# Extra TensorE matmuls at both ends of the attention stage of an attention, dense and expert kernel

## What was changed

TensorE gets matmuls of the 128x128 bf16 identity with itself, whose results nobody reads. 26 of them are issued when five of the steps on GpSimd are done (the first identity is then ready), ahead of the wait for all eleven, into a PSUM bank that is not yet in use. 20 follow the scores of the first pair of units. 10 follow each of the last two slots of the last batch and each of the first four slots behind it, and 16 stand at the end of TensorE's program of this stage, into a bank of scores that has been read. Nothing else differs.

```diff
@@ -42,6 +42,7 @@
 IN_FLIGHT = 2
+WARM_START, WARM_SCORES, WARM_TAIL, WARM_END = 26, 20, 10, 16
 PIECE_PAIRS, TILE_PAIR = (10, 13), 11
@@ -379,9 +380,21 @@
                     transposes(b, j - LAG_T)
                 if run(LAG_PV) and j % 2 == 0:
                     attend(b, j - LAG_PV)
-
+                if b == 0 and j == 0:
+                    keep_warm(WARM_SCORES, ps_o2[1])
+                if b == B and j < MAX_LAG - 1 or b == B - 1 and j >= UNITS - 2:
+                    keep_warm(WARM_TAIL, ps_s4[0])
+
+            def keep_warm(n, bank):
+
+                for _ in range(n):
+                    nc.tensor.matmul(bank[:, 0:P], identb[:], identb[:], start=True, stop=True)
+
+            pe.wait_ge(s_const, 5)
+            keep_warm(WARM_START, ps_o2[1])
             pe.wait_ge(s_const, 11)
             stream(slot)
+            keep_warm(WARM_END, ps_s4[0])
```

## The program it belongs to

```python
def _attn_ref(q, k, v):                       # q, k, v: (4, 8, 576, 64), float32
    scores = np.matmul(q, k.transpose(0, 1, 3, 2)) / np.sqrt(D)
    # heads 0..3: 0 <= rel < 32;  heads 4..7: rel >= 0 and same position modulo 32
    scores = np.where(masks[None], scores, -1e9)
    attn = np.exp(scores - scores.max(-1, keepdims=True))
    attn = attn / (attn.sum(-1, keepdims=True) + 1e-9)
    return np.matmul(attn, v)

def reference(q, k, v, w_in, w_out, w_gate, w1, w2):
    x = _attn_ref(q, k, v).transpose(0, 2, 1, 3).reshape(2304, 512)
    h = x @ w_in                              # (2304, 2048)
    x = (h * np.cos(h)) @ w_out               # (2304, 512)
    return _moe2_ref(x, w_gate, w1, w2)       # 8 experts, 288 tokens each, 512 -> 1024 -> 512
```

## Baseline

| | before |
|---|---|
| time, median of 3 runs | 857.02 us (853.08 to 857.18) |
| profiled execution | 854.69 us, span 852.8 us |
| mean granted TensorE clock | 0.968 |
| TensorE matmul busy | 783.4 us (92%), 5900 instructions |
| VectorE busy | 587.0 us (69%) |
| ScalarE busy | 454.0 us (53%) |
| GpSimd busy | 209.8 us (25%) |

### One profiled run, no edit

How to read it: one execution, slowest core, us unless ns; L and a number is a source line. 1 busy time by engine, 2 the same in 40 slices (tenths; PEclk the granted TensorE clock), 3 DMA queues, 4 the chain that set the end, 5 groups by cost and what they waited for, 6 DMA issues and landing times. The chain is left out here.

```text
span 852.8 us, 16295 instructions
## 1 busy us (share of the span) xinstructions
PE 783.4 (92%) x5900; PEld 709.7 (83%) x5900; DVE 587.0 (69%) x1488; ACT 454.0 (53%) x1057; POOL 209.8 (25%) x258
## 2 busy tenths in 40 slices
PE   6888889999999999999999999625999999999995
PEld 4666678989989999988998999524999999989995
DVE  4999949768786785776878667577886786763211
ACT  4999957555555654545555555103264363363451
POOL 5652202422341151341234111001111211211211
PEclk9999979999999999999999999856999999999999
DMA  5897723555565546656555452128697897987960
GB/s 212 276 299 242 237 85 125 197 204 190 199 195 213 185 174 223 222 171 232 188 199 201 169 178 105 62 91 324 235 339 260 303 329 248 326 307 245 349 226 28
DMA packets 73864, 183.21 MB, mean 215 GB/s; under 512 B 7056, under 2 KB 26000, under 8 KB 73792
## 3 DMA queue, kind: packets, MB, share of 16 engines
q1 hardware_dynamic: 49648, 96.19, 32.1%
q0 software_dynamic: 24000, 85.73, 29.7%
q10 hardware_dynamic: 144, 0.31, 0.1%
HBM read 134.50 MB, written 47.71 MB: 214 GB/s over the span
## 5 line engine op out<-in xcount | busy, mean ns | idle before, releaser
L803 ACT ACTIVATE d_angle<-d_angle 128x384 f32<-128x384 f32 x96 | 50.4, 525 | 154.9 <-DVE d_angle L731 154.9
L667 PE MATMUL d_x<-k_w_hi,d_gh 128*128 128x512 f32 x288 | 114.5, 397 | 0.3 <-DVE d_gl L741 0.3
L669 PE MATMUL d_x<-k_w_lo,d_gh 128*128 128x512 f32 x288 | 114.3, 397 | 0.0
L668 PE MATMUL d_x<-k_w_hi,d_gl 128*128 128x512 f32 x288 | 113.6, 395 | 0.0
L727 DVE TENSOR_SCALAR d_turns<-d_h 128x384 int32<-128x384 f32 x96 | 53.2, 555 | 70.5 <-PE d_h L650 70.5
L603 POOL DMA_DIRECT2D w_low<-k_raw x64 | 36.5, 571 | 265.1 <-DVE k_raw L771 265.1
L741 DVE TENSOR_TENSOR d_gl<-d_angle,d_gh 128x384 fp32r<-128x384 f32 x96 | 68.5, 714 | 31.6 <-ACT d_gh L812 28.2
L1431 ACT ACTIVATE k_w_hi<-k_raw 128x1024 fp32r<-128x1024 f32 x64 | 67.4, 1053 | 34.1 <-DMA k_raw<-in_w 34.1
L650 PE MATMUL d_h<-k_xh,k_w_hi 128*128 128x384 f32 x384 | 83.8, 340 | 1.7 <-PEq L139 1.7
L650 PE MATMUL d_h<-k_xh,k_w_lo 128*128 128x384 f32 x384 | 83.4, 339 | 0.0
L650 PE MATMUL d_h<-k_xl,k_w_hi 128*128 128x384 f32 x384 | 83.3, 339 | 0.0
(11 more groups left out here) (196 smaller groups left out, 1724.5 us busy)
## 6 DMA issues: line engine op xcount, KB each, us to landing
k_raw<-in_w POOLq DMA_DIRECT2D x64, 512.0 KB, 5.0
w_low<-k_raw POOLq DMA_DIRECT2D x64, 512.0 KB, 3.0
k_raw<-in_w SPq DMA_DIRECT2D x64, 512.0 KB, 6.4
k_w_lo<-w_low SPq DMA_DIRECT2D x64, 512.0 KB, 7.7
a_v<-in_vW SPq DMA_DIRECT2D x16, 384.0 KB, 6.7
a_q<-in_qT SPq DMA_DIRECT2D x16, 288.0 KB, 3.4
x<-k_plain SPq DMA_DIRECT2D x16, 288.0 KB, 6.0
x_rows<-d_xs SPq DMA_DIRECT2D x18, 256.0 KB, 2.1
```

Of the source, the lines that this page charges most:

```text
L667: nc.tensor.matmul(ps_x[m][:], gh[f % GR][:, g], wh[1][:, w], start=f == 0, stop=False)
L668: nc.tensor.matmul(ps_x[m][:], gl[f % GR][:, g], wh[1][:, w], start=False, stop=False)
L669: last = nc.tensor.matmul(ps_x[m][:], gh[f % GR][:, g], wl[1][:, w], start=False, stop=f == FC - 1)
```

## Timing with the edit

The kernel now needs 0.51% less time.

The changed kernel took 851.15 us (median of 5 runs, 849.76 to 852.59), the kernel before 855.48 us beside it (median of 5, 853.08 to 857.18): a ratio of 0.9949 with a 95% interval of 0.9933 to 0.9965, some 4.4 us. Run a second time unaltered, against 18 runs of the kernel before, it gave 0.9955 (0.9940 to 0.9969), some 3.8 us. Both intervals are clear of 1, and both include a gain of 0.5%.

The account below looks back on a forecast made before the run. It took VectorE and ScalarE to bound the steady attention and TensorE the dense stage, with TensorE at half speed early in both. 2.9 + 2.1 = 5.0 us off 857.0 gave 852.0 us, range 848.0 to 856.0.

Parts of the forecast that it names:

- That the granted clock of the first windows can't be trusted, and durations can: Attention start: windows print 1.00, yet twelve score matmuls take 1.60 us early and 0.90 late; durations are trusted.
- The gain at the start: Attention start: about 2.4 us of ScalarE's lost time and half a microsecond off the first scores, about 2.9 us.
- the second term: Attention start: half a microsecond off the first scores, through TensorE's faster speed.
- No net gain in the tail of the attention: Attention tail: transposes and products about 0.8 us faster, but 36 matmuls behind the last product can delay the barrier.
- 2.1 us at the dense start: Dense start: if the speed holds over the barrier, 4.3 us of half-speed work shrink to about 2.2.
- That the shift reaches the end: Rest of the kernel: everything behind is on the path, so the whole 5.0 us reach the end.
- The way to the other side: Start and tail: added matmuls delay scores and barrier, the clock falls again; 1 to 2 us added, 858.5 us.

## Afterwards

### Why the prediction was right

In short, it forecast 852.0 us, 5.0 us off, from 2.9 us at the start of the attention, 2.1 us at the start of the dense layers and nothing in the tail of the attention. Measured were 851.15 us, and gains of 4.4 and 3.8 us in two measurements, which lie on either side of the 0.5% (4.3 us) that it gave a chance of 0.58 to be exceeded. The main cause is TensorE's speed: the added matmuls make it rise before the attention's first units wait for it, and keep it up over the barrier into the dense layers. With the same number of added matmuls, each streaming 2 columns instead of 128, the early scores stayed at 1.60 us a dozen, the dense start at 1.48 us a group, and the time did not fall (ratio 1.0015, 0.9995 to 1.0035). With the 128 columns the second dozen of scores takes 0.90 us and a dense group 0.86.

- **That the granted clock of the first windows can't be trusted, and durations can.** Right, and the whole forecast hung on it. The windows print 1.00 from the first microsecond on in both kernels, while the same twelve matmuls took 1.60 us before and 0.90 us after. The full speed and half speed are the two levels of 2.4 and 1.2 GHz that the windows name 1.00 and 0.50 elsewhere: where the clock of 0.50 is recorded, at the dense start, groups take 1.48 us, and at 1.00 they take 0.86. The Trainium skill warns in "TensorE: Matmul & The Clock Gate", Part 1 (HAM trace caveats), that the recorded clock events of this chip are not always to be trusted; the first windows of these traces agree.
- **The gain at the start, 2.9 us (2.4 of ScalarE's idle time and 0.5 on the first scores).** The sum was right, the second term was not. With the matmuls at the start alone, the transposes near the end of the attention (14th of the 16 units of the last batch) came 2.8 us earlier. In the full change ScalarE worked 5.68 instead of 3.24 of the 6 us from 14 to 20: the 2.4. But the first scores were read at 7.66 us instead of 7.72, because the speed rose only as they ended; in place of the missing 0.4 us ScalarE gained 0.3 from 10 to 12 us (1.88 us of work instead of 1.61). That the two made the forecast's total is luck. VectorE's waits in the first 20 us fell from 11.4 to 8.4 us.
- **No net gain in the tail of the attention (0.8 us won on the last transposes and products, and lost to the matmuls behind them).** Right, in size and reason. With the tail's matmuls alone the stretch from those transposes to the first dense matmul took 7.59 us against 7.55, although the last product took 0.72 us instead of 1.23. The 36 matmuls behind that product end last and hold up the barrier. Without the last 16 the stretch took 6.75 us, and the clock still held: the 0.8 us are there, and ScalarE's last copy, with SyncE's issue of its store, sets the barrier as in the kernel before.
- **2.1 us at the dense start.** Right for TensorE's own work: the fifth group of four matmuls starts 2.86 us after the first instead of 4.97, 2.1 us less. The forecast left out that another engine takes some of it back. The first matmul of the second layer then waits 0.56 us for VectorE instead of 0.29, so that it comes 1.85 us sooner after the dense start, and 1.9 us stand at the first output rows.
- **That the shift reaches the end.** True of the two traces of the full change (4.9 and 5.0 us at the last expert product), not of all executions. With the start alone a lead of 2.8 us shrank to 1.3 in the first expert. In the three traces in which the granted clock fell to 0.50 there, between 593 and 598 us, it took 57.1 to 57.9 us from the last dense rows to the first expert product; in the five others 55.6 to 55.9. That fall, 1.3 to 2.2 us, hit traces with three different leads. It was not in the forecast, and both traced executions of the full change happened to escape it. Both lie at the fast end of their runs, which fits a median gain below the traced one; how often the fall occurs was not measured.
- **The way to the other side: that the added matmuls push the scores back, or that the clock falls again in the first units.** The 26 matmuls took 0.11 us each and put the first mask matmul off by 0.1 us at most (5.41 us instead of 5.29). The fall happened, though not as the prediction had it: in one trace with the start of the full change the clock rose about 1 us sooner, and from 13.1 us on TensorE ran at half speed for some 7 us. That cut the lead from 2.8 us to 1.6 and did not make the kernel slower. TensorE's work ahead of the fall does not explain it: it was busy 2.40 of the 4 us from 8 to 12, with pauses of 0.64 and 0.96 us, and in the second trace of the full change, which kept its speed, 2.39 us with pauses of 0.64 and 0.97.

Open stays what the 20 matmuls behind the first scores are worth: without them (and without the last 16) the clock fell at 13.3 us, but with them it fell in one trace of four. Open too is the tail's share in the median: its trace was 2.0 us ahead, but the timed runs with the tail alone gained 1.0 us, with an interval that still holds no gain (ratio 0.9988, 0.9974 to 1.0002).

### What to carry to other kernels

Compare the durations of one form of matmul early and late in a stage: where they differ by nearly two, TensorE runs at half speed, whatever the granted clock prints, and idle time ahead of that stage can be filled with matmuls that nobody reads. Fill it only up to the moment at which the next engine would release the barrier, since each further matmul there is on the path (16 of them cost 0.8 us here). Judge such a change by many timed runs as well as by traces: a lead of 2.8 us won early was cut to 1.3 us in a later stage in one trace, because the clock fell there, and kept in another.

### What the hardware showed beyond that

- The point at which the clock rises is not fixed by the code. With the same 26 matmuls from 2.51 us on, the first twelve scores took 1.44, 1.54, 1.31, 1.08 and 0.97 us in five traces. The Trainium skill says in "TensorE: Matmul & The Clock Gate", Part 1, that the activity is judged on a free-running schedule, so that the point of the rise varies from run to run; these five durations agree.
- A rise that comes sooner isn't always better: the two traces with the earliest rise (1.08 and 0.97 us) are the two that lost the speed again at 13 us, the other three kept it.
- The clock fell without any long pause of TensorE, and it did not fall each time that the same work ran: at 13.1 us after pauses of 0.64 and 0.96 us, where another trace with these pauses kept it; and in the experts after a pause of 1.4 us that all eight traces have, where three lost it and five did not.
